# Powers of lambda loaded from DRAM tables, a longer first segment of weight products, and merged DMAs in a fused attention and MLP kernel

**Profile.** The page is one execution under the profiler, slowest core; times in us unless marked ns, Lnnn a source line. Parts: engine busy times, 40 slices in busy tenths (PEclk is TensorE's granted clock), DMA queues, the critical chain, the costliest instruction groups (busy, mean ns, idle before and its releaser), DMA issues.

```text
span 512.4 us, 9127 instructions
## 1 busy us (share of the span) xinstructions
PE 506.8 (99%) x3580; PEld 418.4 (82%) x3580; DVE 355.3 (69%) x539; ACT 201.2 (39%) x356; POOL 93.7 (18%) x101
## 2 busy tenths in 40 slices
PE   8999999999999999999999999999999999999996
PEld 6888888888788888888888888888888888888885
DVE  4667456767786876877665777597777746878962
ACT  5454243443556433333311546443333214473510
POOL 2213123111122311333300020323333300000000
PEclk9999999999999999999999999999999999999999
DMA  8998583533121111111010021212121116240102
GB/s 276 346 393 297 160 301 87 174 132 126 42 84 42 42 41 42 42 42 41 8 35 0 22 83 34 84 49 93 61 74 63 41 43 211 97 144 0 43 21 103
DMA packets 26666, 51.46 MB, mean 100 GB/s; under 512 B 3824, under 2 KB 4088, under 8 KB 26624
## 3 DMA queue, kind: packets, MB, share of 16 engines
q1 hardware_dynamic: 24144, 43.39, 25.2%
q10 hardware_dynamic: 2448, 7.49, 4.5%
q0 software_dynamic: 32, 0.00, 0.0%
HBM read 45.63 MB, written 5.25 MB: 99 GB/s over the span
## 4 chain that ended last, share of the span: by engine, by line
PE 99%; DVE 0%; DVEq 0%; issue 0%
PE acc L1449 12%; PE acc L1451 11%; PE acc L1450 11%; PE hid L1662 10%; PE hid L1661 10%; PE hid L1660 10%; PE hid L1449 7%; PE hid L1451 7%; PE hid L1450 7%; PE hid L1481 1%; PE hid L1496 1%; PE acc L1788 1%; PE acc L1787 1%; PE acc L1786 1%; PE hid L1509 1%; PE hid L1520 1%
## 5 line engine op out<-in xcount | busy, mean ns | idle before, releaser
L1449 PE MATMUL acc<-g_hi,wb 128*128 128x512 f32 x224 | 87.6, 391 | 0.0
L1450 PE MATMUL acc<-g_lo,wb 128*128 128x512 f32 x224 | 87.2, 389 | 0.0
L1451 PE MATMUL acc<-g_hi,wb 128*128 128x512 f32 x224 | 87.2, 389 | 0.0
L716 POOL TENSOR_TENSOR w_in_lo_place<-stage 128x256 f32<-128x256 f32 x16 | 13.1, 817 | 210.9 <-PE hid L1662 120.9
L1449 PE MATMUL hid<-xy_hi,wa_hi 128*128 128x512 f32 x128 | 50.2, 393 | 0.0
L1451 PE MATMUL hid<-xy_hi,wa_lo 128*128 128x512 f32 x128 | 49.8, 389 | 0.0
L1450 PE MATMUL hid<-xy_lo,wa_hi 128*128 128x512 f32 x128 | 49.8, 389 | 0.0
L1660 PE MATMUL hid<-wa_hi 128*128 128x512 f32 x128 | 49.8, 389 | 0.0
L1661 PE MATMUL hid<-wa_lo,wa_hi 128*128 128x512 f32 x128 | 49.8, 389 | 0.0
L1662 PE MATMUL hid<-wa_hi,wa_lo 128*128 128x512 f32 x128 | 49.8, 389 | 0.0
L1449 PEld LDWEIGHTS acc<-g_hi,wb 128*128 128x128 f32 x224 | 42.0, 188 | 8.8
(11 more groups left out here) (228 smaller groups left out, 933.2 us busy)
## 6 DMA issues: line engine op xcount, KB each, us to landing
stage<-weights SPq DMA_DIRECT2D x109, 256.0 KB, 3.1
w_out_place<-attn ACTq DMA_DIRECT2D x12, 512.0 KB, 5.2
x_hi_place<-attn SPq DMA_DIRECT2D x4, 512.0 KB, 8.8
w_out_place<-attn SPq DMA_DIRECT2D x4, 512.0 KB, 7.4
w_dram<-x_lo_place SPq DMA_DIRECT2D x8, 256.0 KB, 5.4
stage<-w_dram SPq DMA_DIRECT2D x8, 256.0 KB, 2.7
outT<-x_hi_place SPq DMA_DIRECT2D x7, 256.0 KB, 3.0
x_lo_place<-attn SPq DMA_DIRECT2D x2, 512.0 KB, 7.3
```

The source lines that it names most:

```text
L716: nc.gpsimd.tensor_tensor(s_1, a21, a22, ALU.add).then_inc(s_made, 1)
L1449: nc.tensor.matmul(out, w_hi, a_hi, start=first, stop=False)
L1450: nc.tensor.matmul(out, w_hi, a_lo, start=False, stop=False)
L1451: return nc.tensor.matmul(out, w_lo, a_hi, start=False, stop=final)
```

**Timings so far.**

| what | value |
|---|---|
| median of 3 runs | 513.8 us (513.75 to 514.41) |
| the profiled execution's own time | 514.19 us |
| span of the profile | 512.4 us |
| TensorE matmul busy | 506.8 us, 99% |
| VectorE busy | 355.3 us, 69% |
| ScalarE busy | 201.2 us, 39% |
| GpSimd busy | 93.7 us, 18% |
| chain that ended last, on TensorE | 99% |
| granted TensorE clock, mean | 0.999 |

**Task.**

```python
def _attn_ref(q, k, v, lam):          # q, k, v: [2, 8, 768, 64], lam: [8]
    ...
    rel = pos[:, None] - pos[None, :]
    Dmask = np.where(rel >= 0, lam[:, None, None] ** rel[None, :, :], 0.0)
    lam_pow = lam[:, None, None] ** (pos[None, :, None] + 1)
    lam_block = lam ** block
    for b in range(nb):
        sl = slice(b * block, (b + 1) * block)      # block = 64
        qb, kb, vb = (q[:, :, sl], k[:, :, sl], v[:, :, sl])
        intra = np.einsum('bhic,bhjc->bhij', qb, kb) * Dmask[None]
        intra = np.einsum('bhij,bhjd->bhid', intra, vb)
        inter = np.einsum('bhid,bhde->bhie', qb * lam_pow[None], kv_state)
        out[:, :, sl] = intra + inter
        rev_pow = lam[:, None, None] ** (block - 1 - pos[None, :, None])
        kb_dec = kb * rev_pow[None]
        kv_state = lam_block[None, :, None, None] * kv_state + np.einsum('bhsd,bhse->bhde', kb_dec, vb)

def _moe_ref(x, w_in, w_out):         # [1536, 512] @ [512, 2048] @ [2048, 512]
    h = x @ w_in
    return np.maximum(0.01 * h, h) @ w_out

def _moe2_ref(x, w1, w2, w3, w_out):  # w1, w2: [512, 1024], w3: [1024, 1024], w_out: [1024, 512]
    return ((x @ w1) * (x @ w2) @ w3) @ w_out
```

**Change tried.**

`k_pow` and `q_pow` are no longer made by matmuls. `q_pow` is loaded from the stored rows by two DMAs of SP, after the two of the decay mask; the last column of the decay mask takes the place of `k_pow`. The selector and its load, twelve matmuls and two copies are gone. The first segment has 20 products in place of 16, the next two 8 and 10 in place of 10 and 12. The first half of w3 @ w_out is copied before weight tile w3 10 and not before w3 11. SP loads the raw w3 @ w_out by two DMAs of four tiles in place of eight, and stores the first token block of the output by two DMAs of two tiles in place of four.

```diff
 EARLY_CHUNKS = TOK // CHUNK
-SEGMENTS = [16, 10, 12, 10, 10, 6]
+SEGMENTS = [20, 8, 10, 10, 10, 6]
 POW_STEPS = 8
-POW_COPY_AFTER = 6
 WARM_UP = 4
...
     return i // 2 + (F2 if kind == "w12" else 0)
-COPY_BEFORE = [("w3", K34 + RING34 - 1), ("out", W_OUT_AHEAD)]
-def build(nc, attn, lam, head_selector, weights, outT):
+COPY_BEFORE = [("w3", K34 + RING34 - 2), ("out", W_OUT_AHEAD)]
+def build(nc, attn, lam, weights, outT):
     with ExitStack() as ctx:
         def sb(name, shape, dt=F32, scope=None):
             return (scope or ctx).enter_context(nc.sbuf_tensor(name, shape, dt))
...
         decay = sb("decay", [P, H, BLOCK])
         q_pow = sb("q_pow", [P, PAIRS, 1, BLOCK])
-        k_pow = sb("k_pow", [P, H, 1])
-        selector = g[0:H, 0, :].rearrange("h (a m) -> h a m", a=PAIRS)
         pow_row = g[0:H, 1, 0:2 * BLOCK]
...
             return xy_hi[:, row, tokens(0)], wb[:, F1 - 2 + row // 2, row % 2, :]
-        def raw34(f):
-            return (x_hi_place if f < ROWS else x_lo_place)[:, f % ROWS, tokens(1)]
         def quarters34(i, j):
             return (x_hi_place if j == 0 else x_lo_place)[:, :, TOK + WIDE * i:TOK + WIDE * (i + 1)]
...
         w34_acc = [hid[:, 0, 0, :], hid[:, 0, 1, :], acc[:, 0, :], acc[:, 1, :]]
-        q_spread = acc[:, 2, 0:PAIRS * BLOCK].rearrange("p (a i) -> p a i", a=PAIRS)
-        k_spread = acc[:, 3, 0:H]
         def hidden_bank(n):
             return hid[:, 0, n % 2, :]
...
         lam_loaded = sem("lam_loaded")
         pow_chain = sem("pow_chain")
         pow_stored = sem("pow_stored")
-        selector_loaded = sem("selector_loaded")
         decay_loaded = sem("decay_loaded")
-        pow_spread = sem("pow_spread")
-        k_pow_copied = sem("k_pow_copied")
-        q_pow_copied = sem("q_pow_copied")
+        q_pow_loaded = sem("q_pow_loaded")
         q_and_k_loaded = [sem(f"q_and_k_loaded{i}") for i in range(len(places))]
         values_loaded = [sem(f"values_loaded{i}") for i in range(len(places))]
         staged = [sem(f"staged{i}") for i in range(STAGE)]
...
             every_shift = bass.AP(pow_dram, 0, [[1, BLOCK], [2 * BLOCK, H], [1, BLOCK]])
             for b in range(2):
                 sp.dma_start(decay[half(b), :, :], every_shift).then_inc(decay_loaded, 16)
+            for hh in range(2):
+                of_head = bass.AP(pow_dram, 2 * BLOCK * hh + BLOCK, [[0, D], [4 * BLOCK, PAIRS], [1, BLOCK]])
+                sp.dma_start(q_pow[half(hh), :, 0, :], of_head).then_inc(q_pow_loaded, 16)
             for w in range(12, len(EARLY_34)):
                 load_weight(w)
             w = len(EARLY_34)
...
                 load_weight(w)
                 if ORDER[w] == ("again", 5):
                     wait_then_step(g1_ready, F2)
-                    for f in range(F2):
-                        sp.dma_start(raw34(f), w34_dram.ap()[f]).then_inc(raw34_loaded, 16)
-            for d in range(KD_TILES):
-                wait_then_step(out_ready, d + 1)
-                sp.dma_start(outT[d, :, tokens(0)], place_of_out(d, 0)).then_inc(out0_stored, 16)
+                    for i, place in enumerate([x_hi_place, x_lo_place]):
+                        tiles = w34_dram.ap()[ROWS * i:ROWS * (i + 1)].rearrange("f p c -> p f c")
+                        sp.dma_start(place[:, :, tokens(1)], tiles).then_inc(raw34_loaded, 16)
+            for i in range(2):
+                wait_then_step(out_ready, 2 * i + 2)
+                tiles = outT[2 * i:2 * i + 2, :, tokens(0)].rearrange("d p c -> p d c")
+                sp.dma_start(tiles, x_hi_place[:, 2 * i:2 * i + 2, tokens(0)]).then_inc(out0_stored, 16)
             for d in range(2):
...
             sp.dma_start(outT[0, :, tokens(2)], second_of_out(0)).then_inc(out_stored, 16)
             wait_then_step(last_made, 2)
             sp.dma_start(outT[1, :, 2 * TOK:2 * TOK + WIDE], second_of_out(1)[:, 0:WIDE]).then_inc(out_stored, 16)
-            wait_then_step(out0_stored, 16 * KD_TILES)
+            wait_then_step(out0_stored, 16 * 2)
             wait_then_step(out_stored, 16 * 8)
             wait_then_step(tail_stored, 16)
...
             def decay_keys(c):
                 pool.wait_ge(values_loaded[PLACES[c]], loads_of(c))
                 keys = qkv(c)[:, KC, :].rearrange("p (h d) -> p h d", h=H)
-                nc.gpsimd.tensor_tensor(keys, keys, k_pow[:, :, :].to_broadcast([P, H, D]), ALU.mult).then_inc(k_decayed, 1)
+                nc.gpsimd.tensor_tensor(keys, keys, decay[:, :, BLOCK - 1:BLOCK].to_broadcast([P, H, D]), ALU.mult).then_inc(k_decayed, 1)
             def decay_queries(c):
                 if c == 0:
-                    pool.wait_ge(q_pow_copied, 1)
+                    pool.wait_ge(q_pow_loaded, 32)
                 else:
                     pool.wait_ge(chunk_done, c)
                 pool.wait_ge(q_and_k_loaded[PLACES[c]], loads_of(c))
...
                 pool.wait_ge(s_made, 4 * e + 3)
                 nc.gpsimd.tensor_tensor(s_4, a12, s_2, ALU.subtract).then_inc(s_made, 1)
-            pool.wait_ge(k_pow_copied, 1)
+            pool.wait_ge(decay_loaded, 32)
             for c in range(NCHUNK):
                 decay_keys(c)
                 decay_queries(c)
...
         @block.scalar
         def _(act):
             act.dma_start(pow_row[:, BLOCK:BLOCK + 1], lam).then_inc(lam_loaded, 16)
-            act.dma_start(selector, head_selector).then_inc(selector_loaded, 16)
             def place_is_free(name):
...
                     act.wait_ge(right_made, MADE_G[t, row] + 1)
                 if t == T4:
-                    act.wait_ge(out0_stored, 16 * KD_TILES)
+                    act.wait_ge(out0_stored, 16 * 2)
                 nc.scalar.copy(parts_of_g(t, row)[0], exact_of_g(t, row)).then_inc(right_hi_done, 1)
...
                 hi, lo = dest(ORDER[w])
                 lo_part(lo, staged_tile(w, lo), hi, split_done)
-            for w in range(POW_COPY_AFTER):
-                weight_lo(w)
-            dve.wait_ge(pow_spread, 1)
-            nc.vector.tensor_copy(k_pow[:, :, :], k_spread.rearrange("p (h o) -> p h o", o=1)).then_inc(k_pow_copied, 1)
-            nc.vector.tensor_copy(q_pow[:, :, 0, :], q_spread).then_inc(q_pow_copied, 1)
-            for w in range(POW_COPY_AFTER, len(EARLY_34)):
+            for w in range(len(EARLY_34)):
                 weight_lo(w)
             block_decay = q_pow[:, :, 0, BLOCK - 1:BLOCK].to_broadcast([P, PAIRS, D])
...
                     nc.vector.tensor_tensor(sums[t], a, b, ALU.subtract).then_inc(t_made, 1)
             dve.wait_ge(decay_loaded, 32)
+            dve.wait_ge(q_pow_loaded, 32)
             w = len(EARLY_34)
             for s in range(1, EARLY_CHUNKS + 1):
                 mask(s - 1)
...
                 a11, a21, a12, a22 = [quarters34(a, b) for b in range(2) for a in range(2)]
                 a, b, op = {S1: (a21, a22, ALU.add), S3: (a11, a21, ALU.subtract), S2: (sum34(S1), a11, ALU.subtract),
                             S4: (a12, sum34(S2), ALU.subtract)}[i]
-                dve.wait_ge(raw34_loaded, 16 * F2)
+                dve.wait_ge(raw34_loaded, 16 * 2)
                 if i == S2:
                     dve.wait_ge(s34_made, 1)
                 if i == S4:
...
             def score(c):
                 pe.wait_ge(q_and_k_loaded[PLACES[c]], loads_of(c))
-                if c == 0:
-                    pe.wait_ge(k_pow_copied, 1)
-                else:
+                if c > 0:
                     pe.wait_ge(masked, c)
                     pe.wait_ge(state_ready, states(c))
                 for p in range(PAIRS):
...
                 nc.tensor.matmul(w34_acc[slot], w3(0)[0][:, cols], wl(0)[1], start=False,
                                  stop=False).then_inc(w34_done, 1)
-            pe.wait_ge(selector_loaded, 16)
-            pe.wait_ge(pow_chain, POW_STEPS)
-            for p in range(PAIRS):
-                nc.tensor.matmul(q_spread[:, p, :], selector[:, p, :], pow_row[:, BLOCK:2 * BLOCK], start=True, stop=True)
-            for b in range(2):
-                last = nc.tensor.matmul(k_spread[half(b), :], pow_row[:, BLOCK - 1:2 * BLOCK - 1], selector[:, :, 0:P:D],
-                                        start=True, stop=True, skip_group_check=True)
-            last.then_inc(pow_spread, 1)
             w34_products(HALF, first_product(1))
             score(0)
             keys_by_values(0)
...
     arrays = {
         "attn": np.ascontiguousarray(attn),
         "lam": np.ascontiguousarray(np.asarray(lam).reshape(H, 1)),
-        "head_selector": np.ascontiguousarray(np.repeat(np.eye(H, dtype=np.float32), D, axis=1).reshape(H, PAIRS, P)),
         "weights": np.ascontiguousarray(np.concatenate([w3_t, w_last, by_hidden(w_in), moe_w_out.reshape(F1, P, TOK), w12])),
     }
     nc = bacc.Bacc("TRN2", target_bir_lowering=False, num_devices=1)
```

**After the run.** About level: a run takes 0.36% less time than it did.

The kernel after the change takes 512.18 us (median of 6 runs, 511.62 to 512.81); the kernel before, beside it, 513.85 us (513.29 to 514.50). The ratio is 0.9964, with a 95% interval of 0.9954 to 0.9974: faster by 0.36%, between 1.3 and 2.4 us. The profiled execution of after took 512.28 us.

A forecast was written before the change was run, and what follows sets the result against it. The prediction took TensorE to bound the kernel, busy 339.90 of the 340 us between 60 and 400. 1.2 us of removed matmuls plus about 0.1 gave 513.8 - 1.3 = 512.5 us, between 511.8 and 513.4.

The forecast's parts named there:

- The removed matmuls: TensorE's start: without twelve small matmuls the first full product, at 9.87 us, would start near 8.69, a gain of 1.2 us.
- a slow first step: TensorE's first full product: its successor follows after 0.34 us where later ones are 0.23 apart; about 0.1 us more gained.
- A microsecond saved at the start arrives at the end: TensorE, busy 339.90 of 340 us, passes an early gain to the end unless a tile or buffer comes too late.
- The late half-microsecond of tiles and keys: Weight queue and GpSimd: 128 KB more delays tiles 0.4 us, perhaps one; keys start near 16.5, not 14.75; all still in time.
- The first copy of the accumulators: ScalarE's copy, at 30.71 before, begins sooner; its first bank is free near 30 and wanted near 31.3 us.
- The merged DMAs: SP's merged stores and loads move the same bytes, off the chain; no gain was counted for them.

**Why the time came out in the forecast range, for half of the reason.**

**The main cause.** The change gains about 2.0 us of span by two effects of like size. TensorE no longer runs the spread at the start, which puts it 1.43 us ahead, of which 0.94 reach the end. And VectorE's program is one instruction shorter, so that no block of code is fetched between the last stores and their receipts (it comes behind the end of the span): the last store's landing takes 1.8 us and not 2.9. One instruction added to VectorE's program, with all else as changed, brings the 8 KB code packet and the 2.9 us back (513.32 us against 512.18); one taken from it in the kernel before (one copy in place of two) removes both (513.46 us against 513.83 beside it). In spans: 512.4 - 1.43 + 0.49 - 1.07 = 510.4.

**The removed matmuls: right, and a little small.** The forecast was 1.2 us of time on TensorE plus 0.1 for a slow first step. The first full product starts 1.30 us earlier and the slow step goes, 1.43 us in all. What was small is the time at which the matmuls ahead of the spread would hand on: it was put at 0.6 us behind the start of their last pair, and in the kernel after it is 0.46 (8.11 to 8.57). With the spread put back in, unread, the kernel took 512.93 us, 0.0021 of the ratio above the changed one, or 1.1 us, which is the net of the 1.43 us and the pause told next. What was called twelve matmuls is six instructions, each of which the trace shows as two records.

**A microsecond saved at the start arrives at the end: wrong by a third.** The reason given was that TensorE is busy for 339.90 of 340 us, so nothing holds it. But 0.49 us were lost near 95 us, in a run of sixteen small-matmul records that has no wait in it. With 26 idle instructions put into TensorE's program while it waits for its first tiles, the pause is gone, and the way from the first full product to the last matmul is 0.49 us shorter. So the pause hangs on the length of TensorE's program. The likely reading, which no row names, is that the shorter program lay otherwise in its code blocks and one block came late: a 16 KB code packet starts within 92.9 to 95.4 us in the changed kernel, and none does with the idle instructions. The Trainium skill, on the page "Runtime: NRT & Kernel Launch", section "Instruction fetch mechanics", says that the sequencer fetches its next page of code while it runs the present one and that a crossing is mostly hidden. Of the 28 packets of queue 8, TensorE's 16 KB code packets, in the kernel after only one is followed by such a pause, so the trace agrees with "mostly".

**What the sum left out: the tail.** The sum had one term and took what follows the last matmul as fixed. It fell by 1.07 us, from 4.41 to 3.34. That it hangs on the length of VectorE's program, 706 or 705 instructions, is shown both ways by the two runs above. The same section of the Trainium skill gives 16 KiB as the block. The trace shows that size on queue 8, but 8 KB on queue 14, which carries the packet in the tail, and the trace decides. And the page "DMA: Bandwidth & Descriptors" of the Trainium skill, section "Queues, rings and completion order", says that a DMA engine takes turns between the queues it has work for, packet by packet. The trace fits it, though it does not say which of the DMA engines a packet ran on: the code packet starts between 510.70 and 510.74 and takes 0.3 us, behind the store's data, and the last receipt's packet follows it at 511.05. The rest, 0.7 us, lies between that packet and the landing: 1.03 us in the kernel before (511.05 to 512.08), 0.35 in the kernel after (509.72 to 510.07). It comes with the code packet in each of the three kernels that have it (the one before, the same with the merged DMAs alone, and the changed one with one instruction more for VectorE), and why is open.

**The late half-microsecond of tiles and keys: right that it costs nothing.** The forecast was that 128 KB more in 256-byte pieces would put the fourteenth tile's split at 21.7 us, needed at 23.4. It ended at 20.64 (in the kernel before 20.69), and TensorE did not wait. GpSimd's first keys were forecast for 16.5 and start at 17.17; the decayed queries behind them end at 19.5, and TensorE starts on keys by values at 20.06. The first copy of the accumulators was forecast to be free near 30 and wanted near 31.3: ScalarE's two copies run from 29.26 to 30.54, and the product starts at 31.12. Whether the first segment of 16 would have made TensorE wait for those keys was not tried. In the kernel before, the same matmuls began at 18.77, and the keys are now ready at 18.23, so with TensorE 1.43 us ahead it probably would have.

**The merged DMAs: right that they bring nothing.** The merged loads and stores alone, put into the kernel before, took 513.62 us beside 513.89 (ratio 0.9999, 0.9987 to 1.0012). The first theory of the experiments, that SP's shorter program had removed the code packet, fell with this run, which still has it, and with SP's program made long again in the changed kernel, which has none (512.51 us).

**So the range held, the sum did not.** The forecast of 1.3 us from TensorE alone measured 0.94, and 1.07 us came from a place that was not looked at. That the time still fell in the range is in part luck: one unseen term took 0.49 us away and the other added 1.07. Without the second effect the time would have been near 513.3, as the run with VectorE's program one instruction longer was.

**What to carry to other kernels.**

Before a microsecond is booked, read the last few microseconds as well: list every packet between the last store's issue and its receipt, and if a code packet is among them, change the length of the programs, each engine's by itself, before any cause is named. A gain of one microsecond on a chain of half a thousand should be followed to the end by the starts of the same instruction in both traces; the place where the lead shrinks names the next cost. A change that takes instructions out of an engine's program can change when its code is fetched, as one instruction of VectorE's did here, so its gain is to be measured beside a version with idle instructions in their place.

**What the runs showed that was not expected.**

- One instruction in VectorE's program, executed in the first microseconds, moves the end of a 512 us kernel by about 1.1 us: 1.8 or 2.9 us to the last landing, in eight profiles without exception (three with the code packet, five without).
- With an 8 KB code packet of 0.3 us in the tail, the last receipt lands 1.07 us later. Only the sixteenth of sixteen receipts is late, and most of the delay (0.7 us) lies behind the start of its own packet.
- The code packet does not vanish with the shorter VectorE program. In the five kernels without it in the tail, an 8 KB packet starts 1.07 to 1.09 us behind the end of the span. Another one, 0.95 or 0.96 us behind the end, stands only in the three kernels with the long SP program (337 instructions), where nothing of the kernel waits for it.
- TensorE pauses for about half a microsecond in the middle of unguarded small matmuls, at the same instruction in three kernels whose TensorE program has the same length (0.49, 0.53 and 0.40 us in the changed kernel, with SP's program long again and with VectorE's one longer), and not in the one with 26 idle instructions more.
- The first tiles' arrival differs between the profiles: with the spread in place, TensorE's lead on the kernel before was 0.48, 0.04 and -0.39 us at 12 us. It may be one reason why kernels that differ by the same 1.07 us in the tail differ in their medians by 0.4 to 1.1; the intervals of these medians are as wide as that.
